# Moving the narrowing products behind a token group's last set, and the first batch's token sums into pairs 5 and 6 of attention

**Profiler page.** How to read it: one execution, slowest core, us unless ns; L and a number is a source line. 1 busy time by engine, 2 the same in 40 slices (tenths; PEclk the granted TensorE clock), 3 DMA queues, 4 the chain that set the end, 5 groups by cost and what they waited for, 6 DMA issues and landing times.

```text
span 829.6 us, 12187 instructions
## 1 busy us (share of the span) xinstructions
PE 789.2 (95%) x4403; PEld 725.6 (87%) x4403; DVE 562.0 (68%) x867; ACT 458.3 (55%) x733; POOL 538.6 (65%) x529
## 2 busy tenths in 40 slices
PE   7999999999998999998899999988999989899998
PEld 6999999999787899997799999977899967799996
DVE  6888888887787545556765544686566797565564
ACT  4888988898885442333433323434555554544533
POOL 4666776776987977776765667476567775356520
PEclk9999999999999999999899999998999999999999
DMA  6897567544100222121011112001221120201002
GB/s 153 197 171 151 139 120 160 127 87 118 36 1 25 77 77 77 52 77 51 26 41 37 51 51 77 26 1 51 64 90 52 51 101 26 102 25 35 17 1 76
DMA packets 61930, 60.08 MB, mean 72 GB/s; under 512 B 28384, under 2 KB 51632, under 8 KB 61872
## 3 DMA queue, kind: packets, MB, share of 16 engines
q1 hardware_dynamic: 61712, 59.32, 27.4%
q10 hardware_dynamic: 160, 0.00, 0.0%
HBM read 37.75 MB, written 3.15 MB: 49 GB/s over the span
## 4 chain that ended last, share of the span: by engine, by line
PE 70%; DVE 14%; ACT 8%; issue 6%; POOL 1%; DMA 0%; SPq 0%; DVEq 0%; ACTq 0%; POOLq 0%
PE ps L729 10%; PE ps L730 10%; PE ps L731 10%; PE ps L759 8%; PE ps L771 5%; PE ps L770 5%; PE ps L772 5%; PE ps L760 4%; PE ps L695 4%; ACT ph L884 3%; DVE xop L1193 3%; ACT probs L888 2%; DVE probs L1168 2%; PE ps L712 2%; PE ps L683 2%
## 5 line engine op out<-in xcount | busy, mean ns | idle before, releaser
L729 PE MATMUL ps<-xop,wset 128*128 128x384 f32 x560 | 195.3, 349 | 24.9 <-DVE u L1246 8.4
L730 PE MATMUL ps<-xop,wset 128*128 128x384 f32 x560 | 192.5, 344 | 0.0
L731 PE MATMUL ps<-xop,wset 128*128 128x384 f32 x560 | 191.5, 342 | 0.0
L500 POOL TENSOR_TENSOR wset<-stage,wset 128x512 fp32r<-128x512 f32 x39 | 59.3, 1520 | 144.8 <-ACT wset L929 144.8
L1246 DVE TENSOR_TENSOR u<-ps,u 128x384 f32<-128x384 f32 x144 | 79.6, 553 | 106.7 <-PE ps L731 106.5
L729 PEld LDWEIGHTS ps<-xop,wset 128*128 128x128 f32 x560 | 107.3, 192 | 44.0 <-issue 12.5
L730 PEld LDWEIGHTS ps<-xop,wset 128*128 128x128 f32 x560 | 107.7, 192 | 3.8
L1179 DVE TENSOR_TENSOR pl<-ps,ph 128x768 fp32r<-128x768 f32 x96 | 91.5, 955 | 27.6 <-ACT ph L884 26.6
L731 PEld LDWEIGHTS ps<-xop,wset 128*128 128x128 f32 x560 | 107.6, 192 | 0.0
L475 POOL TENSOR_SCALAR probs<-probs,small 128x768 f32<-128x768 f32 x96 | 86.5, 908 | 25.6 <-DVE small L1173 22.8
L888 ACT ACTIVATE probs<-probs,small 128x768 f32<-128x768 f32 x96 | 90.0, 937 | 11.2 <-DVE probs L1168 10.8
(11 more groups left out here) (136 smaller groups left out, 1718.1 us busy)
## 6 DMA issues: line engine op xcount, KB each, us to landing
stage<-in_moe_w_in_dram SPq DMA_DIRECT2D x16, 512.0 KB, 4.0
stage<-in_moe_w_out_dram SPq DMA_DIRECT2D x14, 512.0 KB, 3.6
stage<-in_moe_w_gate_dram SPq DMA_DIRECT2D x12, 512.0 KB, 4.0
stage<-in_moe_w_val_dram SPq DMA_DIRECT2D x12, 512.0 KB, 3.4
ops<-qh SPq DMA_DIRECT2D x15, 384.0 KB, 5.3
ops<-kh SPq DMA_DIRECT2D x28, 192.0 KB, 5.3
qn<-in_q_dram SPq DMA_DIRECT2D x16, 192.0 KB, 4.5
kn<-in_k_dram SPq DMA_DIRECT2D x16, 192.0 KB, 5.6
```

The source lines that it names most:

```text
L729: pe.matmul(dst, high[:, c, :], high_x(r)[:, c, :], start=(c == 0), stop=False)
L730: pe.matmul(dst, high[:, c, :], low_x(r)[:, c, :], start=False, stop=False)
L731: last = pe.matmul(dst, low[:, c, :], high_x(r)[:, c, :], start=False, stop=(c == 1))
```

**Starting point.**

- time, median of 3: 828.76 us (826.84 to 830.24)
- profiled execution, its own time: 831.71 us
- span of the profiled execution: 829.6 us
- PE busy: 789.2 us, 95% of the span
- DVE, ACT, POOL busy: 562.0, 458.3, 538.6 us
- granted PE clock, mean: 0.986
- DVE emptying of an output half before set 24's clamp, two copies: 1.22 and 0.68 us
- DVE emptying of one product's bank, mean: 0.55 us

**Task.**

```python
def _attn_ref(q, k, v, proj):            # q, k, v: (2, 8, 768, 64), proj: (64, 6)
    # bucket of a row: 6 sign bits of row @ proj
    mask = q_bucket[:, :, :, None] == k_bucket[:, :, None, :]
    scores = np.where(mask, scale * q @ k.T, -1e9)
    attn = softmax(scores)
    return attn @ v

def _moe_ref(x, w_gate, w_val, w_out):   # x: (1536, 512), d_ff 1536
    gate = 1.0 / (1.0 + np.exp(-(x @ w_gate)))
    return gate * (x @ w_val) @ w_out

def _moe2_ref(x, w_in, w_out):           # d_ff 2048
    h = x @ w_in
    g = np.where(h >= 1, h, np.where(h <= -1, 0.0, (h + 1) ** 2 / 4))
    return g @ w_out

# output = moe2(moe(attention, its heads put side by side: 1536 tokens x 512))
```

**Change tried.** Narrowing units no longer stand in the first set of a group, nor in set 13. The last set of a group has none between its later products; it gets a block of 12 units (layer 1) or 24 (layer 2) behind its last product. The token sums, roundings and rests of the next group are placed behind the last set's products on DVE and ACT, among the last tiles' work. For batch 0's first group, POOL makes the four sums in pairs 5 and 6, in a buffer of their own that lies under the weights of set 1, and rounds four of the seven parts in pair 7.

```diff
-        wset = sb("wset", [P, 2, 2, R, 2, P], F32R)
+        wset0 = sb("wset0", [P, 2, R, 2, P], F32R)
+        under = ExitStack()
+        early = sb("early", [P, 4, 2, G], F32, under)
+        under.close()
+        wset1 = sb("wset1", [P, 2, R, 2, P], F32R)
...
+        LOW0, HIGH0, HIGH0_POOL = (0, 1, 4, 5, 2, 3, 6), (0, 1, 6), (4, 5, 3, 2)
...
-                for n, (ii, uu) in enumerate(FIRST_X):
-                    if (i, u) == (ii, uu):
-                        first_x(n)
-            pool.wait_ge(x_low, 3)
+                if i == NP - 3 and u in (4, 7, 10):
+                    first_sum(0 if u == 4 else 2, (u - 7) // 3)
+                if i == NP - 2 and u in (4, 7, 10):
+                    first_sum(1 if u == 4 else 3, (u - 7) // 3)
+                if i == NP - 1 and u % 3 == 1:
+                    first_high(HIGH0_POOL[u // 3])
...
             def units(n, r):
+                ends = n + 1 in FIRSTS
+                if n < 2 or n in FIRSTS or n == FIRSTS[1] + 1:
+                    return 0
                 if n < N1:
-                    return int(n > 1 and (r > 2 if n % 2 == 0 else r < 4))
-                if n == N1:
-                    return (0, 0, 0, 2, 3, 3, 0)[r]
+                    if ends:
+                        return 3 * KT if r == R - 1 else 0
+                    return int(r > 2 if n % 2 == 0 else r in (0, 1, 2, 4))
+                if ends:
+                    return 4 * T if r == R - 1 else 2 if r < 2 else 0
                 if n in (N1 + 1, FIRSTS[3] + 1):
-                    return (0, 0, 0, 0, 2, 3, 3)[r]
-                if n == FIRSTS[3]:
-                    return (2, 2, 1, 2, 3, 3, 3)[r]
+                    return (0, 0, 1, 1, 2, 2, 2)[r]
                 return (2, 2, 1, 1, 2, 2, 2)[r]
...
             def round_w(n):
                 if n > 1:
                     act.wait_ge(p_done, R * (n - 1))
+                else:
+                    act.wait_ge(x_low, R - 1)
...
+            def sums_ahead(n):
+                if n + 2 in FIRSTS:
+                    sum_x(group_of(n) + 1, 0)
+                    sum_x(group_of(n) + 1, 1)
+
+            def rests_behind(n):
+                g = group_of(n)
+                empty(n, 1)
+                rest_x(g, 5)
+                empty(n, 2)
+                rest_x(g, 6)
+                empty_y(g - 1)
...
+            def value_set(n):
+                t, g = 2 * pair_of(n), group_of(n) + 1
+                empty(n, 1)
+                empty(n, 2)
+                gate_quarter(n)
+                for r in (3, 4, 5, 6):
+                    empty(n, r)
+                gate_tiles(n)
+                if n + 1 in FIRSTS:
+                    rest_tile(t)
+                    rest_x(g, 0)
+                    rest_x(g, 1)
+                    rest_tile(t + 1)
+                    rest_x(g, 2)
+                    rest_x(g, 3)
+                    sum_x(g, 2)
+                    sum_x(g, 3)
+                    rest_x(g, 4)
```

More of the change, by code:

```diff
@@ L197, in weights @@
         def weights(n, part):
-            return wset[:, n % 2, part]
+            return (wset0, wset1)[n % 2][:, part]
         LEFT = (0, 4, 1, 5, 3, 2, 6)
@@ L223, in low_x, with high_ready @@
             return xop[:, r, 1]
-        t1_first = wsum.rearrange("p a c m -> p (a c m)")[:, 0:2 * G].rearrange("p (c n) -> p c n", c=2)
         def raw_x(g, r):
-            b = g % B
-            return {0: block_x(b, 0, 0), 1: xt[:, 1], 2: block_x(b, 1, 0), 3: xt[:, 0],
-                    4: xt[:, 0] if g else t1_first, 5: xt[:, 1], 6: block_x(b, 1, 1)}[r]
-        def low_count(g, r):
-            return R * g + (r + 1 if g else (1, 2, 4, 5, 3, 6, 7)[r])
-        def high_count(g, r):
-            return R * g + r + 1 - 2 if g or r == 6 else r + 1
+            if r in (0, 2, 6):
+                return block_x(g % B, r // 2 % 2 if r < 6 else 1, r // 6)
+            k = {1: 1, 3: 0, 4: 2, 5: 3}[r]
+            return early[:, k] if g == 0 else xt[:, k % 2]
+        LOW0, HIGH0, HIGH0_POOL = (0, 1, 4, 5, 2, 3, 6), (0, 1, 6), (4, 5, 3, 2)
+        def low_count(g, r):
+            return R * g + r + 1 if g else LOW0.index(r) + 1
+        def high_ready(g, r):
+            if g == 0 and r in HIGH0_POOL:
+                return x0_high, HIGH0_POOL.index(r) + 1
+            return x_high, R * (g - 1) + len(HIGH0) + r + 1 if g else HIGH0.index(r) + 1
         def hidden(pp, second):
@@ L544, in first_set, with first_sum @@
                     split(4, True, slice(5, 7), wsum[:, 2:4]).then_inc(w_split, 1)
-            def first_x(n):
+            def first_sum(k, half=None):
                 b11, b12, b21, b22 = (block_x(0, a, c) for a, c in ((0, 0), (0, 1), (1, 0), (1, 1)))
[L549 to L559, removed]
+                dst = early[:, k]
+                if k == 0:
+                    pool.tensor_tensor(dst, b22, b12, ALU.subtract).then_inc(x0_sums, 1)
+                if k == 1:
+                    pool.wait_ge(x0_sums, 3)
+                    pool.tensor_tensor(dst, early[:, 0], b11, ALU.add).then_inc(x0_sums, 1)
+                if k == 2:
+                    pool.tensor_tensor(dst[:, half], b12[:, half], b11[:, half], ALU.subtract).then_inc(x0_sums, 1)
+                if k == 3:
+                    pool.wait_ge(x0_sums, 4)
+                    pool.tensor_tensor(dst[:, half], b21[:, half], early[:, 1, half], ALU.subtract).then_inc(x0_sums, 1)
@@ L560, in first_x, with first_high @@
+            def first_high(r):
+                if r == 4:
                     for xx in range(2):
                         pool.wait_ge(copied[(NP - 1) % 2][xx], all_copied(NP - 1, xx))
[L562 to L570, removed]
+                if r == 5:
+                    pool.wait_ge(x0_sums, 6)
+                if r == 3:
+                    pool.wait_ge(scores_ready, U * (NP - 1))
+                pool.tensor_copy(high_x(r), raw_x(0, r)).then_inc(x0_high, 1)
@@ L917, in round_x @@
                         act.wait_ge(y_dve, g - 1)
-                elif r in (1, 3):
-                    act.wait_ge(x0_sums, 2)
+                elif r == 1:
+                    act.wait_ge(x0_sums, 4)
                 act.copy(high_x(r), raw_x(g, r)).then_inc(x_high, 1)
@@ L982, in gate_set @@
                 first_product(n)
-                round_tile(2 * pp - 2)
                 if after:
-                    round_x(g, 5)
-                    round_x(g, 6)
-                round_tile(2 * pp - 1)
+                    empty_y(g - 1)
+                else:
+                    round_tile(2 * pp - 2)
+                    round_tile(2 * pp - 1)
                 round_w(n + 1)
@@ L1005, in value_set @@
                     round_wo(f, (narrow(2 * f + 1), narrow(2 * f)))
-                if n == FIRSTS[1] + 1:
-                    empty_y(0)
                 if ahead:
-                    for r in (2, 3, 4):
+                    t = 2 * pair_of(n)
+                    round_x(g + 1, 2)
+                    round_x(g + 1, 3)
+                    round_tile(t)
+                    round_tile(t + 1)
+                    for r in (4, 5, 6):
                         round_x(g + 1, r)
@@ L1016, in hinge_set @@
                 first_product(n)
-                round_tile(t - 2)
                 if n in FIRSTS:
[L1019 to L1022, removed]
+                    empty_y(g - 1)
+                else:
+                    round_tile(t - 2)
+                    if t > TILES1:
+                        hinge_part(t - 1)
                 if ahead:
@@ L1025, in hinge_set @@
                     round_x(g + 1, 1)
-                round_tile(t - 1)
+                if n not in FIRSTS:
+                    round_tile(t - 1)
                 if n + 1 < NSETS:
@@ L1040, in hinge_set @@
                 if ahead:
-                    round_x(g + 1, 4)
-                if n in (N1, FIRSTS[3]):
-                    empty_y(g - 1)
+                    round_tile(t)
+                    hinge_part(t + 1)
+                    round_tile(t + 1)
+                    for r in (4, 5, 6):
+                        round_x(g + 1, r)
             act.dma_start(projn[0:D, :], proj).then_inc(proj_in, 16)
@@ L1076, in _ @@
             first_product(0)
-            round_x(0, 2)
+            for xx in range(2):
+                act.wait_ge(coded[(NP - 1) % 2][xx], all_coded(NP - 1, xx))
+            round_x(0, 6)
             high_probs(STEPS - 3)
@@ L1080, in _ @@
             high_probs(STEPS - 1)
-            round_x(0, 3)
             round_w(1)
-            for xx in range(2):
-                act.wait_ge(coded[(NP - 1) % 2][xx], all_coded(NP - 1, xx))
-            round_x(0, 6)
             copy_last(2 * NH - 2)
@@ L1187, in rest_x @@
             def rest_x(g, r):
[L1189 to L1192, removed]
+                dve.wait_ge(*high_ready(g, r))
                 dve.tensor_tensor(low_x(r), raw_x(g, r), high_x(r).bitcast(F32), ALU.subtract).then_inc(x_low, 1)
@@ L1287, in empty_y @@
```

(71 more changed lines are left out.)

11 lines of the change are left out of this document (removed).

**Estimate beforehand.** PE was taken as the limit within a group, DVE's token work as what ends PE's waits at the three group starts. 829 - 19 + 2 = 812 us; allowing for unseen chains 814 us, range 806 to 826.

**Effect.** New time over old: 0.9828, so faster.

The changed kernel took 815.59 us (median of 4 runs, 812.24 to 817.96), the kernel before beside it 828.62 us. The ratio is 0.9828, with a 95% interval of 0.9805 to 0.985. The profiled execution took 817.96 us with a span of 816.2 us, against 831.71 and 829.6 us before; both profiled executions are slower than their medians. The forecast was 814 us, range 806 to 826.

A forecast was written before the change was run, and what follows sets the result against it.

The forecast's parts named there:

- The main cause: At three group starts, DVE's token work between bank emptyings holds PE; beside a narrowing block, operands should be nearly ready.
- About 6 us were to come back at each of the three starts: Group starts: about 33 us lost to idle PE and clock, 13 to stay, so about 19 us come back.
- The waits that were to remain: Each start: possibly 1 us for the block's middle tile; some 2.5 us in the first set for rests and output copies.
- 4 to 5 us a start: What stays at each group start, waits plus part of the lost clock: 4 to 5 us, 13 in all.
- The end of attention: Idles 7.8 of 87 us; lighter pair 7 may return 1 us, more POOL work in pair 5 cost as much: zero.
- GpSimd was to set the pace of sets 12 and 13: Sets 12 and 13, without narrowing: POOL's weight work, about 7.5 us a set, equals their seven products; 2 us lost.
- chains not seen: Whole kernel: allowance for unseen chains, taking the sum of 812 us to the forecast of 814 us.

The follow-up runs named there:

- The starts' part of the change alone: Kernel before with only the narrowing block behind a group's last set and the token work moved beside it, attention as before: 822.08 us (0.9916).
- the attention part alone: Kernel before with only batch 0's first-group token sums on GpSimd in pairs 5 and 6 and its roundings in pair 7: 825.85 us (0.9962).
- An edit that turns one wait into another of about the same length: Changed kernel with ScalarE's hinge share for set 31's first tile put before its rounding of the next set's weights: 821.56 us (0.9898).

**Why the prediction was right.**

The change gained 13 us, from 828.6 to 815.6 us, and 14.8 had been forecast. The main cause is the one forecast, as it worked at the first two of the three group starts. There VectorE had to prepare eleven token operations in between its emptyings of PSUM banks, and TensorE stood idle 7 us at each and lost clock. Moved beside a block of narrowing matmuls that needs no bank emptied, the same work is mostly hidden: in one profiled execution of each kernel the first start fell from 58.7 to 51.4 us and the second from 53.1 to 47.3. The starts' part of the change alone took 822.08 us against 828.64. With the block taken apart again at the first start and the new order of the engines kept, the kernel took 824.55 us and that start 61.3. At the second start the cause is read from the trace and was not tested. At the third start the mechanism did not pay, and the total came out near the forecast partly by luck.

Point by point:

- About 6 us were to come back at each of the three starts, 19 in all. The first two came out as forecast, 7.3 and 5.8 us. The third went the other way, from 75.8 to 80.8 us. Net this is 8 us by the traces and 7 by the median of the starts' part alone, so this is the term that was mis-sized.
- The waits that were to remain: 1 us in the block, and 2.5 us in a group's first set for token rests and output copies. In the first sets 1.8, 2.9 and 1.9 us were measured, which is about right. In the block it was 1.1 us at the first start, nothing at the second, but 2.9 us at the third. Idle time and lost clock together (the latter estimated as stretch length times missing clock) were to be 4 to 5 us a start. They were 3.1, 5.9 and 16.6.
- What the forecast left out at the third start is upstream of VectorE. SyncE issues loads in program order, and the load of the next widening weights stood behind a load of narrowing weights that waits for GpSimd. GpSimd waited 39.1 us in all for these loads. In the kernel before it had waited 35.7 us, yet only 2 to 4 us of that were in its time; in the changed last set, with its seven products nearly back to back, the delay passed on to ScalarE, VectorE and at the end TensorE. With only these two loads turned, the changed kernel went from 817.77 to 810.46 us and the third start from 78.0 to 71.2. The same edit gave the kernel before 2.3 us (828.09 against 830.39) and took its third start from 75.8 to 71.9. So about 5 of the 7 us by the medians, and 3 by the stretch, were a cost that the change had brought along.
- That is not the whole of the miss. With the loads turned in both kernels, the third start takes 71.9 us in the old arrangement and 71.2 in the new. So even then about 5 of the 6 us forecast for it did not come. TensorE's waits that were left there are 1.9 us behind the output copies and 1.8 and 0.7 us in the set after; with the copies moved behind the set's last emptying as well the start took 69.3 us at full clock. Why this start had so much less to give than the first two stays open.
- The end of attention was counted as zero. It gave 3 us: the attention part alone took 825.85 us (ratio 0.9962, 0.9946 to 0.9977), and in the traces the third set starts 5 us earlier. The forecast set the extra work of GpSimd in pair 5 against the relief in pair 7 and judged them equal. But GpSimd had 8 idle us in a pair of 29 there, and the extra work cost no time, while TensorE's idle time fell from 3.6 to 1.3 us in pair 7 and from 2.7 to 0.2 us in set 0, where it had waited for token rests. With two roundings back on ScalarE, sets 0 and 1 took 23.8 us instead of 21.8; in the time of the kernel this didn't show (817.24).
- GpSimd was to set the pace of sets 12 and 13, for 2 us. It did not: TensorE has no wait for GpSimd in these sets after the change.

So the number was right by errors that cancel, which is luck: by the traces the starts together came out 11 us worse than forecast and attention 5 us better, and 4 us set aside for GpSimd's pace and for chains not seen were not needed. What the evidence also leaves open is how far the third start as it was changed is a loss in the median: arranged as before, that start is 4.1 us shorter in the trace, but the kernel took 816.54 us against 817.77, inside the intervals.

**What to carry to other kernels.**

Work that must happen between two phases is best put beside matmuls that need nothing from the busy vector engine, and behind the last set rather than within it; taken alone at the first start, the new order of the engines without that block was slower (61.3 us for that start, 58.7 before any change). When such a move shortens one stretch, look at everything that feeds it at its old pace: here a queue of loads whose head waited for another engine, worth 2 us while the sets were even, and 7 us once one of them was compressed. An edit that turns one wait into another of about the same length (2.9 us for VectorE into 3.1 for GpSimd) may have made the second one itself. Here it had: with the late loads mended, the second wait was 3.6 us with the edit and 0.4 without. Try such an edit again each time something else is mended. One of the two that had shown nothing, the late output copies, then came with a further gain, to 803.82 us (0.9682 of the kernel before); the other was better left out.

**What the runs showed of the hardware.**

The runs of the changed kernel spread over 812.24 to 817.96 us, and on another chip its median was 817.77. The kernel before spreads no less (826.0 to 834.65 us in 17 runs on one chip). Two profiled executions of the changed program differ at the first start by 4.2 us (51.4 and 55.6 us from set 11 to set 15), and the traces show one way in which this happens. VectorE's last rest before the output copies and GpSimd's first weight split want to start in the same 0.1 us. In the shorter execution VectorE was first:

```profile
397.29 0.95 DVE L1208 TENSOR_TENSOR xop<-x,xop 128x768 fp32r<-128x768 f32 x1
```

```profile
397.35 2.04 POOL L507 TENSOR_TENSOR wset<-stage,wset 128x512 fp32r<-128x512 f32 x1 [7.88 <-ACT wset L943]
```

In the longer one GpSimd was:

```profile
396.96 2.04 DVE L1208 TENSOR_TENSOR xop<-x,xop 128x768 fp32r<-128x768 f32 x1
```

```profile
396.90 1.29 POOL L507 TENSOR_TENSOR wset<-stage,wset 128x512 fp32r<-128x512 f32 x1 [7.88 <-ACT wset L943]
```

Whoever comes second takes 2.04 us instead of 0.95 or 1.29. TensorE's wait for the emptying behind the copies became 2.88 us instead of 1.78, and then the clock fell. The stretch behind the start, in the shorter and in the longer execution:

```profile
400.00:407.00 7.00, 6.41 (x36) 6.21 (x37) 3.80 (x8) 3.84 (x6) 6.54 (x8) 1.00 0.24 77
```

```profile
400.00:407.00 7.00, 5.65 (x18) 5.68 (x19) 3.34 (x7) 1.69 (x2) 4.75 (x5) 0.55 0.24 75
```

The granted clock is 1.00 in one and 0.55 in the other, which is mostly the lower of its two levels (1.2 instead of 2.4 GHz). So between these two executions 0.06 us in the order of two engines went with 1.1 us of idle time and about 3 us of clock.

Seven kernels have this start in the same form, and their traces bear out the first half of that. In three VectorE was first: the wait was 1.78 us, the stretch 51.4 us and the clock full each time. In four GpSimd was first, and the wait was 2.87 or 2.88 us. But of these four the stretch took 55.6 us twice, 54.0 once, and 52.7 once, the last at full clock. At the second start GpSimd was first in all seven, with the same 2.87 us of waiting, and the stretch's clock was 1.00 in one and 0.96 or 0.97 in the others. So the order of the two engines fixes the idle time, and whether the clock falls behind it does not follow from that wait alone. With the output copies late, GpSimd was first in all three kernels at the first start, and it did no harm: a wait of 1.1 us, 51.1 us and full clock each time. The fastest version, which has the turned loads as well, was also the most even (803.37 to 804.87 us in five runs, clock 0.996 to 0.998).

The Trainium skill (SBUF — State Buffer, Who interferes with whom) has VectorE and GpSimd share a pair of ports under an exclusive lock, and the two pairs of rows agree: the later one is longer by about what the earlier one had left to run. The same rule of the Trainium skill would explain why in the kernel before fifteen token rests of one form took between 942 and 3127 ns; no run here took GpSimd away to show it for all of them.

That a load can be late through a wait in the issuing engine alone was seen at 649.7 us, where SyncE had waited 15.6 us for GpSimd before it issued two loads 0.4 us apart. The Trainium skill (DMA: Bandwidth & Descriptors, Anatomy of one DMA — SWDGE (gpsimd) path) says that DMA engines don't wait on semaphores and that the wait is on the issuing sequencer, and the trace agrees.
